# Attention ahead of two MLPs: pairs of heads taken two at a time, scores of both, then transpositions and value products of both

## The chip, the cores and the metric

One core of a Trainium2 chip runs the whole kernel. The metric is device time in microseconds (us) of one launch. The engines of the core work side by side and are tied by semaphores: TensorE (PE; PEld is its weight load), VectorE (DVE), ScalarE (ACT), GpSimd (POOL), and SyncE (SP), which issues the DMAs. PSUM has eight banks of 512 f32 per partition; TensorE writes there.

## The reference

```python
# q, k, v: (2, 8, 768, 64); 4 sink positions, a window of 128
scores = q @ k.T / 8;  keep = (pos_k < 4) | ((0 <= pos_q - pos_k) & (pos_q - pos_k < 128))
a = softmax(where(keep, scores, -1e9))
x = (a @ v), heads side by side                    # 1536 x 512
h = x @ w_in;   g = P(h) / (Q(|h|) + 1e-6)         # P, Q: polynomials with coefficients moe_a, moe_b
y = g @ w_out                                      # 512 -> 2048 -> 512
r = relu(y @ w2_in);  out = (r * r) @ w2_out
```

## The kernel before, in words

**Tiles and pairs.** The 1536 tokens are 12 tiles of 128 (NB = 12; six per batch entry). A tile's eight heads are four pairs (PAIRS = 4), so there are 48 pairs (PAIRS_ALL); pair p belongs to tile i = p // 4. A tile sees its own block of keys and the block before; the first tile of a batch entry (i = 0 and 6) has only its own. The tiles from the third of a batch entry on (FAR: i = 2 to 5 and 8 to 11) also see the four sink keys from afar, and their sinks are weighed apart.

**What happens to a pair.** `scores(p)` on TensorE: three products for each of the two heads (high and low halves of q and k), each over 64 rows, the two heads in the two halves of the array (line 448). `mask_scores` on VectorE (line 852) adds the mask, writes the result to p_sb and finds the row maximum. `exp_pair` on ScalarE (line 655). `turn_p` on TensorE transposes each 128x128 block into a PSUM bank (line 473). `copy_turned` on ScalarE copies that to pt_sb (line 663). `weigh_values` on TensorE multiplies with v (line 497) into one of two output banks, a bank for each half tile.

**What happens to a tile.** `turn_sinks` transposes p_cat, the sink columns of P (line 506); p_cat's high part is a ScalarE copy (line 707), its low part a subtraction on VectorE (line 904). `weigh_sinks` adds the sinks' products (line 516). `normalise`, once per half tile, on VectorE (lines 827 to 833) writes xn. `turn_x` transposes xn (line 524); ScalarE copies it from PSUM as x_hi (line 713), and VectorE subtracts to get x_lo (line 910). x_hi and x_lo are the first MLP's input.

**The order.** Each engine has its own loop over slots s = 0 to 54, with slot s = 4i + g. In slot s TensorE does scores(s), turn_p(s - 3), weigh_values(s - 4); turn_x of tile i - 2 in slots with g = 2, turn_sinks in those with g = 2, weigh_sinks in those with g = 3. The first four slots also hold `keep_busy` matmuls on zeros. The first four up-projections, `up(0, 0..3)` (line 557), stand in slots 49, 50, 52 and 53. Behind the loop down- and up-projections alternate (lines 575, 557, 597) to the end, `down1_tile(0)` first.

**Banks.** Scores use three banks (S_RING = 3): scores(p) waits until the mask of one head of pair p - 1 has been made. The transposed outputs of turn_p, turn_x and turn_sinks take turns in three banks (T_BANKS; near the end two, T_BANKS_LATE). Whoever writes such a bank waits, through `t_bank`, until its last content has been read: by ScalarE for P and the sinks, by VectorE's x_lo for xn.

**GpSimd** makes the high and low halves of k and q for the tiles from 1 on (lines 357 to 368, k_hi, k_lo, q_hi, q_lo) and, behind each tile's, those of two weight tiles (lines 412, 414). TensorE waits for k_split and q_split at a tile's first scores. FREE is the number of out-projection tiles that are split before the scores are done; the memory of the others is shared with the attention's tiles. SP's queue holds the loads of k, q, v and the weights in one written order; the load of v waits for value products. At slot 6 VectorE splits vs_sb, the sinks' values (line 916), once ScalarE has cast them (slot 5).

Of the kernel before, what the change touches and what calls it, by code (L numbers as in the profile page):

```python
# [20 lines left out]
def sink_attention_two_mlps(nc: bass.Bass, n_sink, q_f, k_f, v_t, v_sink, w_in_1, w_out_1,  # L21
# [4 lines left out]
    ACT = mybir.ActivationFunctionType  # L26
# [26 lines left out]
    SLOTS = PAIRS_ALL + 7  # L53
    QB = 2
    PB = 2
    SR = HEADS * NS
    RAWS = 4

    ctx = ExitStack()
    with ctx:  # L60
# [30 lines left out]
        ident = sb("ident", [128, 128], scope=att)  # L91
        mask = sb("mask", [128, 6, 2, SEG], bf16, scope=att)
        p_sb = sb("p_sb", [128, PB, HEADS, 2, SEG], scope=att)
        pt_sb = sb("pt_sb", [128, 2, 2, 2, BLK], scope=att)
        p_cat = sb("p_cat", [128, 3, SR], f32r, scope=att)
        pst_sb = sb("pst_sb", [3 * SR, BLK], f32r, scope=att)
        nmax = sb("nmax", [128, PB, HEADS], scope=att)
# [8 lines left out]
        g_hi = sb("g_hi", [128, 2, CH], f32r)  # L106
        g_lo = sb("g_lo", [128, 2, CH], f32r)
        wo = sb("wo", [128, FT, 2, DM], f32r)
        FREE = 3
        AHEAD = 2  # L110

        def wo_hi(f):
# [5 lines left out]
        ps = ctx.enter_context(nc.psum_tensor("ps", [128, 8, 512], f32))  # L118


        S_BANK, S_RING = 5, 3
        T_BANKS, T_BANKS_LATE = (0, 1, 4), (0, 1)
        O_BANK, O_RING = 2, 2

        H_BANK, H_RING = 4, 4
# [105 lines left out]
        FAR = [i for i in range(NB) if i % NT >= 2]  # L231


        X_SLOTS = [PAIRS * (i + 2) + 2 for i in range(NB - 1)] + [PAIRS * (NB + 1) + 1]


        t_order = []
        for s in range(SLOTS):
            i, g = divmod(s, PAIRS)
            if 3 <= s < PAIRS_ALL + 3:  # L240
                t_order.append(("p", s - 3))
            if s in X_SLOTS:
                t_order.append(("x", X_SLOTS.index(s)))
            if g == 2 and i - 1 in FAR:
                t_order.append(("s", FAR.index(i - 1)))

        T_PLACE, T_LAST = {}, {}
        turn = 0
        for kind, k in t_order:
            banks = T_BANKS if kind == "p" and k < PAIRS_ALL - 3 or kind == "x" and k < NB - 3 or kind == "s" and k < len(FAR) - 1 else T_BANKS_LATE  # L250
            bank = banks[turn % len(banks)]
            turn += 1
            T_PLACE[kind, k] = bank, T_LAST.get(bank)
            T_LAST[bank] = kind, k

# [172 lines left out]
        def _(pe):  # L428
# [49 lines left out]
            def weigh_values(p):  # L478
                i, g = divmod(p, PAIRS)
                half = p // 2  # L480
                bank = O_BANK + half % O_RING
                slots = window(i)[1]
                pe.wait_ge(pt_ready, p + 1)
                if g == 0:
                    pe.wait_ge(v_in[i % KB], 16 * (i // KB + 1))
                    if i == 0:
                        pe.wait_ge(zeros_ready, 1)
                if half >= O_RING and p % 2 == 0:
                    pe.wait_ge(xn_ready, half - O_RING + 1)
                for a in range(2):  # L490
                    h = 2 * g + a
                    c = (h % 4) * VD
                    for j, slot in enumerate(slots):
                        end = i not in FAR and h % 4 == 3 and j == len(slots) - 1

                        own_and_spare = flat[:, bank * CH + c:bank * CH + c + 2 * (4 * VD - c)].rearrange("p (j k) -> p j k", j=2)[:, :, 0:D + 1]
                        last = nc.tensor.matmul(own_and_spare, pt_sb[:, p % 2, a, j, :], v_sb[:, slot, h:h + 2, 0:D + 1],  # L497
                                                start=(h % 4 == 0 and j == 0), stop=end, skip_group_check=True)
                last.then_inc(pv_done, 1)

# [101 lines left out]
                last.then_inc(down2, 1)  # L602


            FIRST_UPS = [PAIRS_ALL + 1, PAIRS_ALL + 2, PAIRS_ALL + 4, PAIRS_ALL + 5]
            pe.wait_ge(idle_ready, 1)
            keep_busy(18, O_BANK)
            for s in range(SLOTS):
# [5 lines left out]
                if 3 <= s < PAIRS_ALL + 3:  # L614
# [12 lines left out]

            LEAD = H_RING
# [14 lines left out]
        def _(act):  # L643
# [13 lines left out]
            def copy_turned(p):  # L657
                i = p // PAIRS
                n = len(window(i)[1])
                act.wait_ge(p_turned, p + 1)  # L660
                if p >= 2:
                    act.wait_ge(pv_done, p - 1)
                nc.scalar.activation(pt_sb[:, p % 2, :, 0:n, :],
                                     ps[:, t_place("p", p)[0], :].rearrange("p (a j n) -> p a j n", a=2, j=2)[:, :, 0:n, :],
                                     ACT.Copy).then_inc(pt_ready, 1)

# [26 lines left out]
            for s in range(SLOTS):  # L693
                i, g = divmod(s, PAIRS)
                if 3 <= s < PAIRS_ALL + 3:
                    copy_turned(s - 3)
                if s < PAIRS_ALL:
                    exp_pair(s)
                if s == PAIRS_ALL + 2:
                    head(0)  # L700
                if g == 0 and i - 1 in FAR:

                    k, own = FAR.index(i - 1), window(i - 1)[2]
# [1 line left out]
                    if k >= 1:  # L705
# [4 lines left out]
                if s in X_SLOTS:  # L710
                    x = X_SLOTS.index(s)
                    act.wait_ge(xt_done, x + 1)
                    nc.scalar.activation(x_hi[:, :, x * BLK:(x + 1) * BLK],
                                         ps[:, t_place("x", x)[0], :].rearrange("p (c n) -> p c n", c=KT),
                                         ACT.Copy).then_inc(xa_hi, 1)
# [6 lines left out]
                if s == 5:  # L722
# [82 lines left out]
        def _(dve):  # L805
# [84 lines left out]
            for s in range(SLOTS):  # L890
# [15 lines left out]
                if s - 1 in X_SLOTS:  # L906
                    x = X_SLOTS.index(s - 1)
                    dve.wait_ge(xa_hi, x + 1)
                    tok = slice(x * BLK, (x + 1) * BLK)
                    nc.vector.tensor_tensor(x_lo[:, :, tok], ps[:, t_place("x", x)[0], :].rearrange("p (c n) -> p c n", c=KT),  # L910
                                            fl(x_hi[:, :, tok]), ALU.subtract).then_inc(xa_lo, 1)
# [8 lines left out]
                if s == PAIRS_ALL + 2:  # L920
                    make_q(0)
                    make_p(0)
                if s == PAIRS_ALL + 3:
                    finish_g(0)

            def split_g(n):
# [95 lines left out]
```

## Time and profile before

| what | value |
|---|---|
| three runs | 646.59, 646.58, 647.20 us; median 646.59 |
| the profiled execution's own time | 643.8 us |
| its span, first to last instruction | 642.1 us, 8757 instructions |
| busy: PE, DVE, ACT, POOL | 633.6 us (99%), 386.2 (60%), 325.4 (51%), 177.0 (28%) |
| last scores begin | 103.09 us |
| first down-projection begins | 125.17 us |

The span is measured on the chip from the first to the last instruction of one profiled execution; its time includes what lies around that. TensorE's ends are modelled, so its busy time overlaps a little and starts are the safer reading.

### The profile page before, as it was taken

The numbers are of one execution on the slowest core, as the hardware profiler recorded it, in microseconds if no ns is written. First come the engines' busy times: TensorE is split into PE (matmuls) and PEld (weight loads), VectorE is DVE, ScalarE is ACT, GpSimd is POOL, SyncE is SP. The second block draws the span as 40 slices with busy tenths as digits, with TensorE's granted clock in tenths as the row PEclk, the third lists the DMA queues.
The fourth block names the chain that finished last, engine by engine and source line by source line (L and its number), as shares of the span: only waits on it lengthen the run. The fifth ranks groups of instructions, "written<-read, shape, count | busy, mean of one in ns | idle before, by whom it ended". The sixth has DMA issues, their size and how long they took to land.

```text
span 642.1 us, 8757 instructions
## 1 busy us (share of the span) xinstructions
PE 633.6 (99%) x3230; PEld 527.4 (82%) x3230; DVE 386.2 (60%) x744; ACT 325.4 (51%) x592; POOL 177.0 (28%) x190
## 2 busy tenths in 40 slices
PE   9899998999999999999999999999999999999997
PEld 7788887888888888888888888888888888888886
DVE  4656654799997999887999856444332222222222
ACT  5776775688875777666777632222222222222212
POOL 8999971122300000000000468885200000000000
PEclk9999999999999999999999999999999999999999
DMA  7444533021110000000000123331010000010001
GB/s 202 130 147 140 169 112 100 4 63 50 51 33 1 0 2 1 1 1 0 2 0 2 49 69 97 98 99 50 1 65 1 1 0 1 0 67 0 2 0 66
DMA packets 27739, 30.08 MB, mean 47 GB/s; under 512 B 14640, under 2 KB 15152, under 8 KB 27696
## 3 DMA queue, kind: packets, MB, share of 16 engines
q1 hardware_dynamic: 27696, 29.52, 15.0%
q8 instruction: 26, 0.43, 0.3%
q14 instruction: 17, 0.14, 0.1%
HBM read 26.36 MB, written 3.15 MB: 46 GB/s over the span
## 4 chain that ended last, share of the span: by engine, by line
PE 95%; POOL 2%; DVE 2%; DMA 1%; issue 0%; ACT 0%; SPq 0%; POOLq 0%
PE ps L557 40%; PE ps L575 20%; PE ps L597 20%; PE ps L497 6%; PE ps L473 3%; PE ps L448 3%; PE ps L524 1%; DMA k_raw<-in_k_f_dram 1%; POOL q_lo L368 1%; POOL k_lo L359 0%; POOL vs_f L385 0%; DVE x_lo L910 0%; DVE xn L833 0%; SPq L293 0%; PE ps L516 0%
## 5 line engine op out<-in xcount | busy, mean ns | idle before, releaser
L557 PE MATMUL ps<-x_hi,wi_hi 128*128 128x512 f32 x384 | 150.1, 391 | 0.0
L557 PE MATMUL ps<-x_hi,wi_lo 128*128 128x512 f32 x384 | 150.0, 391 | 0.0
L557 PE MATMUL ps<-x_lo,wi_hi 128*128 128x512 f32 x384 | 149.4, 389 | 0.0
L953 DVE TENSOR_TENSOR g_lo<-pv,g_hi 128x512 fp32r<-128x512 f32 x48 | 36.3, 757 | 172.1 <-ACT g_hi L780 172.1
L780 ACT ACTIVATE g_hi<-pv 128x512 fp32r<-128x512 f32 x48 | 30.4, 633 | 198.3 <-PE ps L597 190.4
L575 PE MATMUL ps<-g_hi,wo 128*128 128x512 f32 x384 | 126.7, 391 | 0.0
L597 PE MATMUL ps<-wo,g_hi 128*128 128x512 f32 x384 | 126.0, 390 | 0.0
L557 PEld LDWEIGHTS ps<-x_lo,wi_hi 128*128 128x128 f32 x384 | 72.5, 189 | 15.3
L575 PEld LDWEIGHTS ps<-g_hi,wo 128*128 128x128 f32 x384 | 72.1, 188 | 15.6 <-issue 0.7
L557 PEld LDWEIGHTS ps<-x_hi,wi_lo 128*128 128x128 f32 x384 | 72.1, 188 | 15.1
L597 PEld LDWEIGHTS ps<-wo,g_hi 128*128 128x128 f32 x384 | 72.1, 188 | 15.0
L557 PEld LDWEIGHTS ps<-x_hi,wi_hi 128*128 128x128 f32 x384 | 72.1, 188 | 14.8
L575 PE MATMUL ps<-g_lo,wo 128*128 128x512 f32 x192 | 74.7, 389 | 0.0
L597 PE MATMUL ps<-wo,g_lo 128*128 128x512 f32 x192 | 74.7, 389 | 0.0
L412 POOL TENSOR_SCALAR wi_hi<-raw 128x512 fp32r<-128x512 f32 x32 | 19.9, 622 | 192.5 <-PE ps L575 185.2
L852 DVE CUSTOM_DVE_ANT_0 p_sb<-ps,mask 128x264 f32<-128x264 f32 (+1 forms) x96 | 35.4, 406 | 36.8 <-PE ps L448 36.8
L414 POOL TENSOR_TENSOR wo<-raw,wo 128x512 fp32r<-128x512 f32 x32 | 43.0, 1344 | 41.2 <-DVE g_lo L928 39.5
L738 ACT ACTIVATE g_hi<-pv 128x512 fp32r<-128x512 f32 x48 | 30.4, 633 | 46.8 <-DVE pv L887 28.2
L497 PE MATMUL ps<-v_sb,pt_sb 128*128 128x130 f32 x352 | 47.6, 276 | 0.6 <-DVE xn L833 0.5
L414 POOL TENSOR_TENSOR wi_lo<-raw,wi_hi 128x512 fp32r<-128x512 f32 x32 | 47.0, 1469 | 2.7
L949 DVE TENSOR_TENSOR pv<-qs 128x512 f32<-128x512 f32 x48 | 47.2, 982 | 0.0
L497 PEld LDWEIGHTS ps<-v_sb,pt_sb 128*128 128x128 f32 x352 | 43.1, 191 | 1.5 <-issue 1.4
(81 smaller groups left out, 889.4 us busy)
## 6 DMA issues: line engine op xcount, KB each, us to landing
raw<-in_w_in_dram SPq DMA_DIRECT2D x32, 256.0 KB, 2.9
raw<-in_w_out_dram SPq DMA_DIRECT2D x32, 256.0 KB, 2.6
v_sb<-in_v_t_dram SPq DMA_DIRECT2D x12, 256.0 KB, 3.2
out_dram<-raw SPq DMA_DIRECT2D x12, 256.0 KB, 2.3
k_raw<-in_k_f_dram SPq DMA_DIRECT2D x11, 264.0 KB, 4.3
q_raw<-in_q_f_dram SPq DMA_DIRECT2D x11, 256.0 KB, 4.4
k_raw<-in_k_f_dram SPq DMA_DIRECT2D x2, 132.0 KB, 2.5
q_raw<-in_q_f_dram SPq DMA_DIRECT2D x2, 128.0 KB, 2.3
```

Of the source, the lines that this page charges most:

```text
L412: nc.gpsimd.tensor_scalar(hi, raw[:, n % RAWS, :], 1.0, 0.0, ALU.mult, ALU.add).then_inc(w_hi, 1)
L414: nc.gpsimd.tensor_tensor(lo, raw[:, n % RAWS, :], fl(hi), ALU.subtract).then_inc(w_lo, 1)
L448: last = nc.tensor.matmul(ps[:, bank, 0:len(slots) * cols].rearrange("p (j k) -> p j k", k=cols), qq[rows, i % QB, g, :], kk[rows, blocks, ...
L497: last = nc.tensor.matmul(own_and_spare, pt_sb[:, p % 2, a, j, :], v_sb[:, slot, h:h + 2, 0:D + 1], start=(h % 4 == 0 and j == 0), stop=en ...
L557: last = nc.tensor.matmul(ps[:, bank, :], wt[:, f, w], xt[:, d, t], start=(k == 0), stop=(k == 3 * KT - 1))
L575: last = nc.tensor.matmul(ps[:, j, :], wt[:, w], gt[:, n % 2, :], start=(f == 0 and k == 0), stop=(f == FT - 1 and k == 2))
L597: last = nc.tensor.matmul(ps[:, j, :], gt[:, n % 2, g], wt, start=(f == 0 and k == 0), stop=(f == FT - 1 and k == 2))
L738: nc.scalar.activation(g_hi[:, n % 2, :], pv[:, n % 2, :], ACT.Copy).then_inc(ghi_done, 1)
L780: nc.scalar.activation(g_hi[:, n % 2, :], pv[:, n % 2, :], ACT.Copy).then_inc(ghi2_done, 1)
L852: nc.vector.tensor_tensor_reduce(out=p_sb[:, i % PB, h].rearrange("p j k -> p (j k)")[:, 0:n], in0=ps[:, s_bank(2 * p + a), 0:n], in1=mask ...
L949: nc.vector.tensor_tensor(pv[:, n % 2, :], r, r, ALU.mult).then_inc(sq2_done, 1)
L953: nc.vector.tensor_tensor(g_lo[:, n % 2, :], pv[:, n % 2, :], fl(g_hi[:, n % 2, :]), ALU.subtract).then_inc(glo2_done, 1)
```

## The change

The loops of TensorE, ScalarE and VectorE now step by two slots. In a group (slots s and s + 1, s even) TensorE does scores(s), scores(s + 1); then turn_p of pairs s - 2 and s - 1; then weigh_values of pairs s - 4 and s - 3; turn_sinks and turn_x at the end of a tile's first group, weigh_sinks at the end of its second. Scores get four banks (4 to 7), transposed outputs two (0 and 1): even pairs and sinks bank 0, odd pairs and xn bank 1. pt_sb has four places in place of two, and FREE is 2. ScalarE and VectorE take the same work in groups; VectorE does x_lo first in a group and both normalisations of a tile together ahead of the masks, and the split of vs_sb moves from slot 6 to slot 8. The first up-projections stand in the groups of slots 48 (two of them, the first ahead of the transpositions), 50 and 52.

```diff
+    PTB = 4
-        pt_sb = sb("pt_sb", [128, 2, 2, 2, BLK], scope=att)
+        pt_sb = sb("pt_sb", [128, PTB, 2, 2, BLK], scope=att)
-        FREE = 3
+        FREE = 2
-        S_BANK, S_RING = 5, 3
-        T_BANKS, T_BANKS_LATE = (0, 1, 4), (0, 1)
+        S_BANK, S_RING = 4, 4
+        T_BANKS = (0, 1)
-        X_SLOTS = [PAIRS * (i + 2) + 2 for i in range(NB - 1)] + [PAIRS * (NB + 1) + 1]
+        X_SLOTS = [PAIRS * (i + 2) for i in range(NB)]
...
+            bank = {"p": k % 2, "s": 0, "x": 1}[kind]
...
# TensorE
-            for s in range(SLOTS):
+            for s in range(0, SLOTS, 2):
                 i, g = divmod(s, PAIRS)
                 if s < PAIRS_ALL:
                     scores(s)
+                    scores(s + 1)
+                if s == PAIRS_ALL:
+                    up(0, 0)
                 if s < 4:
-                    keep_busy(5, O_BANK)
-                if 3 <= s < PAIRS_ALL + 3:
-                    turn_p(s - 3)
-                if 4 <= s < PAIRS_ALL + 4:
-                    weigh_values(s - 4)
+                    keep_busy(10 if s == 0 else 5, O_BANK)
+                for p in (s - 2, s - 1):
+                    if 0 <= p < PAIRS_ALL:
+                        turn_p(p)
+                for p in (s - 4, s - 3):
+                    if 0 <= p < PAIRS_ALL:
+                        weigh_values(p)
+                if g == 0 and i - 1 in FAR:
+                    turn_sinks(FAR.index(i - 1))
                 if s in X_SLOTS:
                     turn_x(X_SLOTS.index(s))
                 if g == 2 and i - 1 in FAR:
-                    turn_sinks(FAR.index(i - 1))
-                if g == 3 and i - 1 in FAR:
                     weigh_sinks(FAR.index(i - 1))
-                if s in FIRST_UPS:
-                    up(0, FIRST_UPS.index(s))
+                if s in (PAIRS_ALL, PAIRS_ALL + 2, PAIRS_ALL + 4):
+                    up(0, (s - PAIRS_ALL) // 2 + 1)
...
# ScalarE, in a group: p_cat (g == 0), pst_sb (g == 2), x_hi, two copies, two exp_pair
-                if p >= 2:
-                    act.wait_ge(pv_done, p - 1)
+                if p >= PTB:
+                    act.wait_ge(pv_done, p - PTB + 1)
...
+                if s - 2 in X_SLOTS:
+                    x = X_SLOTS.index(s - 2)
...
+                for p in (s - 2, s - 1):
+                    if 0 <= p < PAIRS_ALL:
+                        copy_turned(p)
+                if s < PAIRS_ALL:
+                    exp_pair(s)
+                    exp_pair(s + 1)
...
# VectorE, in a group
+                if s - 2 in X_SLOTS:
...                                                           # x_lo
-                if g == 0 and i >= 2:
+                if g == 0 and 2 <= i <= NB + 1:
                     normalise(2 * (i - 2))
+                    normalise(2 * (i - 2) + 1)
                 if s < PAIRS_ALL:
                     mask_scores(s)
-                if (g == 1 and 2 <= i <= NB) or (g == 0 and i == NB + 1):
-                    normalise(2 * (i - 2) + 1)
-                if g == 1 and i - 1 in FAR:
+                    mask_scores(s + 1)
+                if g == 0 and i - 1 in FAR:                   # p_cat's low part
...
-                if s == 6:
+                if s == 8:                                    # the split of vs_sb
...
-                if s == PAIRS_ALL + 2:
+                if s == PAIRS_ALL:
                     make_q(0)
                     make_p(0)
-                if s == PAIRS_ALL + 3:
+                if s == PAIRS_ALL + 2:
                     finish_g(0)
```

## Rows read from the trace of the kernel before

**Rows 1.** The page of the profile: span, and TensorE's granted clock in 40 slices.

```profile
span 642.1 us, 8757 instructions
...
PEclk9999999999999999999999999999999999999999
```

**Rows 2.** The chain of waits in order of time: start, length (us), what.

```profile
36.49 0.56 PE ps L448 x4
...
45.45 0.57 PE ps L448 x5
...
73.07 0.90 PE ps L497 x8
...
76.01 0.44 PE ps L524 x4
...
125.17 2.97 PE ps L575 x12
```

**Rows 3.** Timeline of GpSimd: start, length, what, idle before it.

```profile
16.63 2.14 POOL L368 TENSOR_TENSOR q_lo<-q_raw,q_hi 128x512 fp32r<-128x512 f32 x1
...
25.31 1.28 POOL L368 TENSOR_TENSOR q_lo<-q_raw,q_hi 128x512 fp32r<-128x512 f32 x1
...
31.18 1.31 POOL L359 TENSOR_TENSOR k_lo<-k_raw,k_hi 128x528 fp32r<-128x528 f32 x1
...
33.16 1.28 POOL L368 TENSOR_TENSOR q_lo<-q_raw,q_hi 128x512 fp32r<-128x512 f32 x1
```

**Rows 4.** Timeline of TensorE: start of tile 2, and behind the last scores.

```profile
18.88 0.39 PE L448 MATMUL ps<-k_hi,q_hi 64*128 64x264 f32 x2 [1.71 <-POOL q_lo L368]
...
105.31 0.63 PE L473 MATMUL ps<-ident,p_sb 128*128 128x128 f32 x4 [1.58 <-DVE x_lo L910]
```

**Rows 5.** Timeline of TensorE, one pair in tile 8, and the next pair's start.

```profile
71.85 0.39 PE L448 MATMUL ps<-k_hi,q_hi 64*128 64x264 f32 x2
72.08 0.28 PE L448 MATMUL ps<-k_hi,q_lo 64*128 64x264 f32 x2
72.20 0.28 PE L448 MATMUL ps<-k_lo,q_hi 64*128 64x264 f32 x2
72.42 0.66 PE L473 MATMUL ps<-ident,p_sb 128*128 128x128 f32 x4
72.91 1.06 PE L497 MATMUL ps<-v_sb,pt_sb 128*128 128x130 f32 x8
73.90 0.39 PE L448 MATMUL ps<-k_hi,q_hi 64*128 64x264 f32 x2
```

**Rows 6.** Table by stretches: busy us of PE, PEld, DVE, ACT, POOL; PEclk; DMA.

```profile
69.40:78.40 9.00, 8.86 (x77) 7.55 (x76) 5.49 (x25) 6.60 (x15) 8.59 (x9) 1.00 0.53 148
103.60:125.10 21.50, 19.38 (x121) 16.44 (x117) 11.06 (x29) 10.74 (x22) 1.89 (x2) 1.00 0.04 13
```

**Rows 7.** Timeline of VectorE: tile 1, tile 3 and tile 8.

```profile
15.97 1.68 DVE L916 TENSOR_TENSOR vs_sb<-vs_f,vs_sb 32x1056 fp32r<-32x1056 f32 x1 [0.38 <-ACT vs_sb L724]
...
31.64 0.90 DVE L904 TENSOR_TENSOR p_cat<-p_sb,p_cat 128x32 fp32r<-128x32 f32 x1
...
72.53 0.43 DVE L852 CUSTOM_DVE_ANT_0 p_sb<-ps,mask 128x264 f32<-128x264 f32 x1 [1.18 <-PE ps L448]
...
73.24 0.16 DVE L827 TENSOR_SCALAR den<-ps 128x4 f32<-128x4 f32 x1
...
73.64 0.42 DVE L833 TENSOR_TENSOR xn<-ps,den 128x256 f32<-128x256 f32 x1
```

**Rows 8.** Groups of instructions by line: busy us, mean ns, idle before and releaser.

```profile
L910 DVE TENSOR_TENSOR x_lo<-ps,x_hi 128x512 fp32r<-128x512 f32 x12 | 8.2, 687 | 1.4 <-ACT x_hi L713 1.4
...
L904 DVE TENSOR_TENSOR p_cat<-p_sb,p_cat 128x32 fp32r<-128x32 f32 x8 | 3.6, 450 | 0.0
```

**Rows 9.** Timeline of ScalarE, the same pair of tile 8.

```profile
73.11 0.60 ACT L663 ACTIVATE pt_sb<-ps 128x512 f32<-128x512 f32 x1 [1.02 <-PE ps L473]
73.61 0.91 ACT L655 ACTIVATE p_sb<-p_sb,nmax 128x264 f32<-128x264 f32 x2
```

More of the change, by code:

```diff
@@ L231, in sink_attention_two_mlps @@
         FAR = [i for i in range(NB) if i % NT >= 2]
-        X_SLOTS = [PAIRS * (i + 2) + 2 for i in range(NB - 1)] + [PAIRS * (NB + 1) + 1]
+        X_SLOTS = [PAIRS * (i + 2) for i in range(NB)]
         t_order = []
-        for s in range(SLOTS):
+        for s in range(0, SLOTS, 2):
             i, g = divmod(s, PAIRS)
-            if 3 <= s < PAIRS_ALL + 3:
-                t_order.append(("p", s - 3))
+            for p in (s - 2, s - 1):
+                if 0 <= p < PAIRS_ALL:
+                    t_order.append(("p", p))
+            if g == 0 and i - 1 in FAR:
+                t_order.append(("s", FAR.index(i - 1)))
             if s in X_SLOTS:
                 t_order.append(("x", X_SLOTS.index(s)))
-            if g == 2 and i - 1 in FAR:
-                t_order.append(("s", FAR.index(i - 1)))
         T_PLACE, T_LAST = {}, {}
-        turn = 0
         for kind, k in t_order:
-            banks = T_BANKS if kind == "p" and k < PAIRS_ALL - 3 or kind == "x" and k < NB - 3 or kind == "s" and k < len(FAR) - 1 else T_BANKS_LATE
-            bank = banks[turn % len(banks)]
-            turn += 1
+            bank = {"p": k % 2, "s": 0, "x": 1}[kind]
             T_PLACE[kind, k] = bank, T_LAST.get(bank)
@@ L496, in weigh_values @@
                         own_and_spare = flat[:, bank * CH + c:bank * CH + c + 2 * (4 * VD - c)].rearrange("p (j k) -> p j k", j=2)[:, :, 0:D + 1]
-                        last = nc.tensor.matmul(own_and_spare, pt_sb[:, p % 2, a, j, :], v_sb[:, slot, h:h + 2, 0:D + 1],
+                        last = nc.tensor.matmul(own_and_spare, pt_sb[:, p % PTB, a, j, :], v_sb[:, slot, h:h + 2, 0:D + 1],
                                                 start=(h % 4 == 0 and j == 0), stop=end, skip_group_check=True)
@@ L602, in down2_tile @@
                 last.then_inc(down2, 1)
-            FIRST_UPS = [PAIRS_ALL + 1, PAIRS_ALL + 2, PAIRS_ALL + 4, PAIRS_ALL + 5]
             pe.wait_ge(idle_ready, 1)
             keep_busy(18, O_BANK)
-            for s in range(SLOTS):
+            for s in range(0, SLOTS, 2):
                 i, g = divmod(s, PAIRS)
@@ L660, in copy_turned @@
                 act.wait_ge(p_turned, p + 1)
-                if p >= 2:
-                    act.wait_ge(pv_done, p - 1)
-                nc.scalar.activation(pt_sb[:, p % 2, :, 0:n, :],
+                if p >= PTB:
+                    act.wait_ge(pv_done, p - PTB + 1)
+                nc.scalar.activation(pt_sb[:, p % PTB, :, 0:n, :],
                                      ps[:, t_place("p", p)[0], :].rearrange("p (a j n) -> p a j n", a=2, j=2)[:, :, 0:n, :],
@@ L691, in invert @@
                 nc.scalar.activation(qa[:, u, :], qa[:, u, :], ACT.Exp, scale=-1.0).then_inc(r0_done, 1)
-            for s in range(SLOTS):
+            for s in range(0, SLOTS, 2):
                 i, g = divmod(s, PAIRS)
[L695 to L698, printed above, removed]
-                if s == PAIRS_ALL + 2:
-                    head(0)
                 if g == 0 and i - 1 in FAR:
@@ L709, in _ @@
                                          ACT.Copy).then_inc(ps_cast, 1)
[L710 to L715, printed above, removed]
                 if g == 2 and i - 1 in FAR:
@@ L721, in _ @@
                     nc.scalar.activation(pst_sb[:], ps[0:3 * SR, t_place("s", k)[0], 0:BLK], ACT.Copy).then_inc(pst_ready, 1)
-                if s == 5:
+                if s - 2 in X_SLOTS:
+                    x = X_SLOTS.index(s - 2)
+                    act.wait_ge(xt_done, x + 1)
+                    nc.scalar.activation(x_hi[:, :, x * BLK:(x + 1) * BLK],
+                                         ps[:, t_place("x", x)[0], :].rearrange("p (c n) -> p c n", c=KT),
+                                         ACT.Copy).then_inc(xa_hi, 1)
+                for p in (s - 2, s - 1):
+                    if 0 <= p < PAIRS_ALL:
+                        copy_turned(p)
+                if s < PAIRS_ALL:
+                    exp_pair(s)
+                    exp_pair(s + 1)
+                if s == 6:
                     act.wait_ge(vs_ready, VS_STEPS)
@@ L888, in finish_g @@
                                                op0=ALU.add, op1=ALU.mult).then_inc(g_done, 1)
-            for s in range(SLOTS):
+            for s in range(0, SLOTS, 2):
                 i, g = divmod(s, PAIRS)
-                if g == 0 and i >= 2:
+                if s - 2 in X_SLOTS:
+                    x = X_SLOTS.index(s - 2)
+                    dve.wait_ge(xa_hi, x + 1)
+                    tok = slice(x * BLK, (x + 1) * BLK)
+                    nc.vector.tensor_tensor(x_lo[:, :, tok], ps[:, t_place("x", x)[0], :].rearrange("p (c n) -> p c n", c=KT),
+                                            fl(x_hi[:, :, tok]), ALU.subtract).then_inc(xa_lo, 1)
+                if g == 0 and 2 <= i <= NB + 1:
                     normalise(2 * (i - 2))
+                    normalise(2 * (i - 2) + 1)
                 if s < PAIRS_ALL:
                     mask_scores(s)
-                if (g == 1 and 2 <= i <= NB) or (g == 0 and i == NB + 1):
-                    normalise(2 * (i - 2) + 1)
-                if g == 1 and i - 1 in FAR:
+                    mask_scores(s + 1)
+                if g == 0 and i - 1 in FAR:
                     k, own = FAR.index(i - 1), window(i - 1)[2]
@@ L905, in _ @@
                                             fl(p_cat[:, 0, :]).rearrange("p (h n) -> p h n", n=NS), ALU.subtract).then_inc(ps_ready, 1)
[L906 to L911, printed above, removed]
-                if s == 6:
+                if s == 8:
                     dve.wait_ge(vs_cast, 1)
@@ L919, in _ @@
                     nc.vector.tensor_scalar(cf[:, 0:4], coef[:, 0:4], -1.0, None, ALU.mult).then_inc(cf_ready, 1)
-                if s == PAIRS_ALL + 2:
+                if s == PAIRS_ALL:
                     make_q(0)
                     make_p(0)
-                if s == PAIRS_ALL + 3:
+                if s == PAIRS_ALL + 2:
                     finish_g(0)
```

2 lines of the change are left out of this document (1 added, 1 removed).

## The prediction, made blind

> **What bounds it now.** I read the page first. TensorE is busy nearly throughout the span of 642.1 us, at full granted clock in every slice [rows 1], so only its order of work and its waits can matter. The chain of waits in order of time then cuts the span in two. From 125.17 us on, up- and down-projections alternate without a gap to the end [rows 2]; the change touches nothing there, and its end follows the first down-projection at a fixed distance (642.1 - 125.17 = 516.9 us). What can move is that 125.17: the attention part plus the first four up-projections. Its beginning is set by GpSimd: TensorE starts the scores of tile 2 at 18.88, when GpSimd's split q_lo of that tile, begun at 16.63, has ended: a wait of 1.71 [rows 3, 4]. From there on the chain is TensorE's own work almost alone, 8.96 us a tile (36.49 to 45.45 [rows 2]). So three things count: the pair's cost on TensorE, its few waits, and GpSimd's start.
>
> The timeline of TensorE shows the pair: 71.85 to 73.90, 2.05 us [rows 5]. Scores 0.57 (to 72.42), transpositions 0.49 (to 72.91), value products 0.99. Inside the scores a step of two heads takes 0.12 (72.08 to 72.20), but the first takes 0.23 and the last 0.22 until the transposition begins: changing between half-height score matmuls and full-height ones costs. Eight value products stand in the chain with 0.90 [rows 2], so 0.09 more is lost before the next scores. The table by stretches gives TensorE's idle time: 0.14 us in tile 8, 2.12 between the last scores and the first down-projection, the longest a wait of 1.58 for x_lo [rows 4, 6].
>
> **The change, part by part.** *Grouping.* The second pair of a group now continues each kind of work: scores 3 x 0.12 = 0.35, four transpositions 0.44 (what turn_x takes in the chain behind value products [rows 2]), eight value products 0.90; 1.69 in place of 2.05, so 0.36 saved. From tile 2 on there are 20 groups: 7.1 us. Bounds: 0.09 a group if only the gap ahead of the scores goes (1.8 us), 0.36 above. I take the upper end, since the steps of 0.12 and the four transpositions are in the trace with just the predecessor that they will have.
>
> *Start.* GpSimd's q_lo of tile 2 took 2.14 us, the next 1.28 [rows 3]. VectorE's split of vs_sb (line 916, both inputs in SBUF) ran beside it, 15.97 to 17.65 [rows 7]. The diff moves that split to slot 8, behind masks that need tile 2's scores. So q_lo ends at 17.9 and TensorE starts tile 2 at 18.0: 0.86 earlier. By then it has done turn_p(5) too, which before came after the wait: 0.44 more. The idle matmuls dropped (20 to 15) stand ahead of this wait and cost nothing. The 0.86 returns to GpSimd's next weights, so q_lo of tile 3 is ready as before at 25.31 + 1.28 = 26.6, while TensorE would come at about 18.0 + 8.6 - 0.7 + 0.2 = 26.1 (8.96 less one transposition of 0.11 and two products of 0.12, since tile 2 has no sinks to do; two groups' saving; one of the new waits below): a wait of 0.5. Later GpSimd needs 7.85 us a tile (q_lo from 25.31 to 33.16) [rows 3], less than TensorE's 8.25 (8.96 - 0.72), and isn't met again.
>
> *Waits that go.* The 0.14 and 2.12 [rows 6]. At the end the new order gives TensorE up(0,0) while the last masks and exponentials finish, and up(0,1), up(0,2) cover the last sinks and normalisations, so I count all 2.26 as gone; if half stays, 1.1 less. The last link (turn_x of tile 11, its two copies, make_q, split_g, down) is as before.
>
> *New waits.* I lay out a first group (slot 4i) of a tile with sinks, from its scores at 0, in durations of TensorE [rows 2, 5]: scores to 0.92, transpositions to 1.85, sixteen value products to 3.64, turn_sinks to 3.75, turn_x to 4.19, next group at 4.28. VectorE does both normalisations first (0.75 each: 73.24 to 73.64, and 0.42 of which the next instruction hides 0.07) and two masks (0.71 each, 72.53 to 73.24 [rows 7]): 2.92. Then comes the p_cat subtraction, which turn_sinks needs; its weights would load at 3.53, so with 0.12 for the signal it is late if the subtraction takes over 0.49. The mean of the eight is 0.45 [rows 8], but one took 0.90 and ended at 32.54, just behind GpSimd's instruction of 31.18 to 32.49 [rows 3, 7]. I take it that the subtraction waits for the rest of GpSimd's current instruction; GpSimd is busy in 8.59 of 9.00 us [rows 6], two thirds of it in instructions of 1.3, the rest in ones of 0.62, so the mean excess over 0.49 is 0.2. Six tiles find GpSimd at work: 1.2 us. Bounds: none, and 6 x (0.90 - 0.49) = 2.5. The Trainium skill (SBUF — State Buffer, section Who interferes with whom) says that a VectorE instruction with two SBUF inputs and a GpSimd one that reads SBUF shut each other out for a whole instruction. By that rule the sum holds these 1.2 us, by the mean of the row it holds none; the one long instance agrees with the rule.
>
> In the second group, turn_p of its odd pair writes bank 1, in which turn_x has just left the transposed output, and t_bank makes it wait for x_lo. Its result can be read at 3.75 + 0.69 = 4.44 (as 72.42 to 73.11 [rows 5, 9]); ScalarE is free at 4.5 (two copies of P from 1.6, 0.50 each, 73.11 to 73.61; two pairs of exponentials at 0.91 less the overlap of 0.08; 0.2 for pst_sb). Copy 0.60, x_lo 0.69 [rows 8]: 5.79, signal 5.91. TensorE would load that transposition's weights at 4.28 + 0.92 + 0.38 = 5.58. Late by 0.33, of which some 0.08 is hidden by the load that it pays anyway: 0.25 in eight tiles with full windows, 2.0. Tile 6 (scores of 128 columns, half of the second group's transpositions): 0.5. Tile 7, with half the value products, reaches it at 4.1 while ScalarE's copy can only start at 3.6: 0.9. Together 3.4; bounds none, and the 1.58 of [rows 4] each time.
>
> *Hidden.* Four score banks: scores(s+1) asks for masks of pair s-1, a whole group old. pt_sb with four places: copy_turned asks for products four pairs back, done in the group before. FREE 3 to 2: one out-projection tile fewer is split early; it is then split after the last scores, in GpSimd's idle time, and down-projection 2 needs it 10 us later; without that cover it costs GpSimd's 1.9 us once. ScalarE does about 6.6 us of work a tile [rows 6], which fits into 8.25, and isn't the limit; its exponentials of a group end some 1 us before their transposition. The loads of v wait in SP's queue for value products at the same place of a tile, with k, q and weights behind them; as TensorE is earlier, so are they.
>
> *Sum:* -0.86 - 0.44 - 7.1 - 2.26 + 0.5 + 1.2 + 3.4 = -5.6 us. The first down-projection starts near 119.6, the span is 636.5, that execution's time 638.2 for 643.8. The runs' median lies 2.8 above the profiled time; I put the 5.6 on it: 646.6 - 5.6 = 641.0.
>
> **Rivals.** *The waits are hidden* (0.18): x_lo and p_cat come sooner than laid out, since VectorE does x_lo first in its group. Then up to 5.1 us more: 635.9 to 639. Against it: the chain turn_x, x_hi, x_lo is three serial links of 0.6 each and TensorE has only 1.8 us of other work for it.
>
> *The change of kind isn't what costs* (0.12): only 0.09 a group is saved, 1.8 in place of 7.1, and the new waits eat the rest: 646.3, no difference. For it: the rows are starts, and ends are modelled. Against it: the same matmul kind shows 0.12 inside and 0.23 at the edges in pair after pair.
>
> *Slower: bank 1 held by x* (0.09). Before, transpositions had three banks until late; the one long wait of the trace (1.58 for x_lo) came where two were left [rows 4]. If each of ten tiles waits that long, that is 15.8 for the 3.4 counted: 641.0 + 12.4 = 653.4. It decides from 0.9 us a tile on ((5.6 + 3.4) / 10). For it: it is the same wait in the same bank. Against it: there TensorE's own scores and VectorE's masks (0.71) stood ahead of x_lo, and both now stand elsewhere.
>
> *Slower through the clock* (0.03). The granted clock is at its full level, 2.4 GHz, in all slices [rows 1], though TensorE waits 1.71 us ahead of tile 2 [rows 4]; in the new order I put this wait at some 2 us (grouping and the dropped idle matmuls lengthen it, the earlier q_lo shortens it). A fall to the lower level, 1.2 GHz, during tile 2 would at most double its 8.3 us: 649. No row here shows that level. The Trainium skill (TensorE: Matmul & The Clock Gate, section PE-mode transpose) says that transpositions don't count as activity for the clock in the way matmuls do, and this change puts them next to each other; by that the risk would be larger in all groups, but in the trace 0.49 of every 2.05 is transposition at full clock.
>
> **Numbers.** Forecast 0.58, with its own range 639 to 644 (waits doubled or half gone, half of the end's wait staying); hidden waits 0.18, no saving 0.12, bank 1 0.09, clock 0.03. A measurement of this kernel tells about 0.2% (1.3 us) from no change. Faster: 0.58 + 0.18 + 0.04 (of the no-saving case, for a saving in between) = 0.80; same 0.08; slower 0.09 + 0.03 = 0.12. The range takes in most of the hidden waits and reaches up to just under the no-saving time: 637.5 to 645.8.
>
> **What would show it.** TensorE's timeline after: twelve score matmuls in 0.92, groups of 4.3 and 4.0 in turn, tile pitch 8.4 to 8.8 for 8.96; tile 2's scores at 18.0; q_lo 1.28 there; waits of TensorE for x_lo about 0.3 once a tile, for p_cat in some; first down-projection near 119.6; clock full. I am wrong if the score block of two pairs takes 1.1, if x_lo waits exceed 0.9, or if VectorE falls behind in first groups so that masks, not x_lo, end the waits.

## The result and the profile after

The changed kernel takes 636.88 us (median of four runs, 636.67 to 637.33); four runs of the kernel before beside it gave 646.59 (643.81 to 647.20). The ratio is 0.9861, 95% interval 0.9839 to 0.9883: faster by 1.4%. I had forecast 641.0, range 637.5 to 645.8: the sign was right, the time lies 0.6 us below the range. Of the two profiled executions, 643.81 became 636.67 and the span of 642.1 became 635.0: 7.1 us, where the sum said 5.6. The medians lie 9.7 apart; the other 2.6 us are what experiments 5, 9 and 10 are about.

The chain of waits after (start, length, what) answers to [rows 2]: the four up-projections, and the first down-projection at 118.02 for 125.17, which is the whole 7.1 us.

```profile
2.67 4.05 DMA k_raw<-in_k_f_dram
...
16.56 2.02 issue
...
101.36 2.73 PE ps L556 x12
...
107.30 2.75 PE ps L556 x12
...
112.08 2.73 PE ps L556 x12
...
115.25 2.77 PE ps L556 x12
118.02 2.96 PE ps L574 x12
```

TensorE's timeline, one tile after (start, length, what), answers to [rows 5]:

```profile
75.49 0.39 PE L447 MATMUL ps<-k_hi,q_hi 64*128 64x264 f32 x2
75.72 0.28 PE L447 MATMUL ps<-k_hi,q_lo 64*128 64x264 f32 x2
...
76.21 0.28 PE L447 MATMUL ps<-k_lo,q_hi 64*128 64x264 f32 x2
76.42 1.09 PE L472 MATMUL ps<-ident,p_sb 128*128 128x128 f32 x8
77.35 1.95 PE L496 MATMUL ps<-v_sb,pt_sb 128*128 128x130 f32 x16
79.14 0.27 PE L505 MATMUL ps<-ident,p_cat 128*96 128x128 f32 x1
79.25 0.60 PE L523 MATMUL ps<-ident,xn 128*128 128x128 f32 x4
79.78 0.39 PE L447 MATMUL ps<-k_hi,q_hi 64*128 64x264 f32 x2
...
80.71 1.26 PE L472 MATMUL ps<-ident,p_sb 128*128 128x128 f32 x8
81.81 1.95 PE L496 MATMUL ps<-v_sb,pt_sb 128*128 128x130 f32 x16
83.52 0.49 PE L515 MATMUL ps<-vs_sb,pst_sb 96*128 96x264 f32 x2
83.94 0.39 PE L447 MATMUL ps<-k_hi,q_hi 64*128 64x264 f32 x2
```

Read the starts. Scores of two pairs take 0.93 (75.49 to 76.42), eight transpositions 0.93, sixteen value products 1.79, as laid out; the dear edges (0.23 from the first score step to the next, 0.21 behind the last) come once for two pairs. The tile is 8.45 us long, for 8.96. In the second group the eight transpositions take 1.10 (80.71 to 81.81): 0.17 is the wait for x_lo, in small steps that show as no idle time.

The waits of TensorE that do show (idle time and releaser in brackets):

```profile
18.58 0.39 PE L447 MATMUL ps<-k_hi,q_hi 64*128 64x264 f32 x2 [2.36 <-issue]
...
27.27 0.39 PE L447 MATMUL ps<-k_hi,q_hi 64*128 64x264 f32 x2 [0.53 <-issue]
...
58.42 0.41 PE L472 MATMUL ps<-ident,p_sb 128*128 128x128 f32 x2 [0.32 <-DVE x_lo L901]
...
65.83 0.63 PE L472 MATMUL ps<-ident,p_sb 128*128 128x128 f32 x4 [0.61 <-DVE x_lo L901]
...
87.99 0.31 PE L505 MATMUL ps<-ident,p_cat 128*96 128x128 f32 x1 [0.25 <-DVE p_cat L915]
```

The first two are tiles 2 and 3 waiting for GpSimd. The profile names no releaser there ("issue"), but each starts 0.10 us behind the end of GpSimd's q_lo of that tile (18.48 and 27.17, below). Behind the last scores there is no wait: in the table by stretches (columns as in [rows 6]) PE is busy without a gap, where [rows 6] had 2.12 us idle.

```profile
69.40:78.40 9.00, 9.00 (x87) 8.23 (x86) 5.81 (x28) 7.22 (x17) 8.67 (x10) 1.00 0.61 176
101.00:119.00 18.00, 18.00 (x108) 15.49 (x107) 10.76 (x25) 10.15 (x20) 0.86 (x2) 1.00 0.06 15
```

The start, in GpSimd's timeline (answers to [rows 3]): q_lo of tile 2 takes 1.26 for 2.14, and the 2.15 has moved to a weight.

```profile
17.22 1.26 POOL L367 TENSOR_TENSOR q_lo<-q_raw,q_hi 128x512 fp32r<-128x512 f32 x1
...
21.09 2.15 POOL L413 TENSOR_TENSOR wi_lo<-raw,wi_hi 128x512 fp32r<-128x512 f32 x1
...
25.91 1.26 POOL L367 TENSOR_TENSOR q_lo<-q_raw,q_hi 128x512 fp32r<-128x512 f32 x1
...
86.58 1.31 POOL L358 TENSOR_TENSOR k_lo<-k_raw,k_hi 128x528 fp32r<-128x528 f32 x1
```

VectorE's, beside these (answers to [rows 7]): the split of vs_sb beside the slow weight, and the one p_cat subtraction that made TensorE wait. It ends at 87.94, just behind GpSimd's instruction (87.89).

```profile
20.78 1.33 DVE L921 TENSOR_TENSOR vs_sb<-vs_f,vs_sb 32x1056 fp32r<-32x1056 f32 x1
...
86.82 1.12 DVE L915 TENSOR_TENSOR p_cat<-p_sb,p_cat 128x32 fp32r<-128x32 f32 x1
```

### The profile page after: what moved, and what is told of

Read it like the earlier page. It is cut to its first block, busy times and chain, and to the rows that moved or that the text cites. A ratio compares the mean times of both kernels' runs of the same rounds, so it can differ in the third digit from the quotient of the medians.

```text
span 635.0 us, 8748 instructions
## 1 busy us (share of the span) xinstructions
PE 625.8 (99%) x3225; PEld 524.5 (83%) x3225; DVE 383.6 (60%) x744; ACT 325.6 (51%) x593; POOL 176.4 (28%) x189
## 4 chain that ended last, share of the span: by engine, by line
PE 95%; POOL 1%; issue 1%; DVE 1%; DMA 1%; ACT 1%; SPq 0%; POOLq 0%; DVEq 0%
PE ps L556 41%; PE ps L574 21%; PE ps L596 21%; PE ps L496 5%; PE ps L472 3%; PE ps L447 2%; PE ps L523 1%; DMA k_raw<-in_k_f_dram 1%; POOL k_lo L358 0%; POOL vs_f L384 0%; PE ps L515 0%; SPq L292 0%; ACT p_sb L658 0%; DVE x_lo L901 0%; POOL q_lo L367 0%
## 5 line engine op out<-in xcount | busy, mean ns | idle before, releaser
L496 PE MATMUL ps<-v_sb,pt_sb 128*128 128x130 f32 x352 | 43.3, 275 | 0.0
L574 PEld LDWEIGHTS ps<-g_lo,wo 128*128 128x128 f32 x192 | 36.2, 189 | 7.7
L596 PEld LDWEIGHTS ps<-wo,g_lo 128*128 128x128 f32 x192 | 36.2, 189 | 7.6
```

Source lines behind the costliest of these rows:

```text
L496: last = nc.tensor.matmul(own_and_spare, pt_sb[:, p % PTB, a, j, :], v_sb[:, slot, h:h + 2, 0:D + 1], start=(h % 4 == 0 and j == 0), stop= ...
L574: last = nc.tensor.matmul(ps[:, j, :], wt[:, w], gt[:, n % 2, :], start=(f == 0 and k == 0), stop=(f == FT - 1 and k == 2))
L596: last = nc.tensor.matmul(ps[:, j, :], gt[:, n % 2, g], wt, start=(f == 0 and k == 0), stop=(f == FT - 1 and k == 2))
```

## Experiments

Times are medians. The kernel before, run beside each batch, gave 646.35 (experiments 1 to 4), 646.01 (5 to 8) and 645.58 (9 to 12).

**1. TensorE's order alone put back to single pairs.**

```
-  scores(s); scores(s + 1); turn_p(s - 2), turn_p(s - 1); weigh_values(s - 4), weigh_values(s - 3)
+  for u in (s, s + 1): scores(u); turn_p(u - 2); weigh_values(u - 4)
```

> The changed kernel with TensorE's order alone put back to one pair at a time (scores of a pair, a turn, a weighing; twice per group); banks, buffers and the order on the other engines stay as changed. Theory (the saving is the two changes between half-height and full-height matmuls that a group no longer has, 0.36 us a group over 20 to 24 groups): slower by 7.1 to 8.6 us less the x_lo waits, which this order covers (about 0.17 us a tile in eight tiles, more in tiles 6 and 7): +5 to +8 us, near 643. Rival (the saving is waits and emptied idle stretches, the change of kind costs only 0.09 us a group): +1.8 us at most, and with the x_lo waits covered about 0 or below, near 636.

Measured: 645.13 us, +8.25 to the changed kernel. Tile 2 starts as in the changed kernel (18.54 for 18.58), the first down-projection 8.65 later (126.62 for 117.97 in the timelines). All ten runs have a mean clock of 0.999 or 1.0. Its TensorE timeline:

```profile
33.54 0.63 PE L472 MATMUL ps<-ident,p_sb 128*128 128x128 f32 x4 [0.51 <-ACT pst_sb L710]
...
37.28 0.39 PE L447 MATMUL ps<-k_hi,q_hi 64*128 64x264 f32 x2
...
37.84 0.66 PE L472 MATMUL ps<-ident,p_sb 128*128 128x128 f32 x4
38.33 1.06 PE L496 MATMUL ps<-v_sb,pt_sb 128*128 128x130 f32 x8
39.32 0.39 PE L447 MATMUL ps<-k_hi,q_hi 64*128 64x264 f32 x2
```

The pair is back at 2.04 us, in the steps of [rows 5]. A tile takes 9.56 (37.28 to 46.84), 1.10 more: 0.72 for two groups' edges, 0.55 for a new wait for pst_sb in tiles with sinks, less the 0.17 for x_lo, which goes. So 0.36 a group is the price of the order, and the rival of 0.09 falls. The waits for pst_sb, 3.5 us over seven tiles, I hadn't foreseen; without them the run would stand near the lower end of what I expected, not 0.25 above the upper.

**2. Scores in twos, but turn, weigh, turn, weigh.**

```
   scores(s); scores(s + 1)
+  for u in (s, s + 1): turn_p(u - 2); weigh_values(u - 4)
```

> The changed kernel with the scores of two pairs still together, but turn, weigh, turn, weigh behind them. Both are full-height. Theory (only the change between half and full height costs): the five blocks of a group cost no more than the three, and the second turn comes about 0.9 us later, so the x_lo waits go (about 0.17 us in eight tiles, 0.2 in another two, 0.5 in tile 6, 0.8 in tile 7, 2.9 in all): -1.5 to -2.9 us, 634.0 to 635.4. Rival (every change of the kind of work costs alike: 0.36 us over the three that a group lost is 0.12 us each): two more changes in each of 24 groups are +5.8 us, less the 2.9 of the waits: about +3 us, 640.

Measured: 636.94 us, no difference to the changed kernel. Neither sum came out as a time. The trace tells the two apart: from 45.64 to 54.15 a tile takes 8.51, of which 0.20 is a wait for pst_sb; without it 8.31, and the changed kernel's 8.46 without its x_lo wait is 8.29. So changing between transpositions and value products, both over all rows, costs nothing that the starts show, and only the edges of the half-height scores do. The x_lo waits went as expected, but for 0.23 in tile 7; pst_sb (0.2 to 0.3) and once p_cat (0.47) took their place. Its profiled execution shows something else, in the table by stretches (PEclk is the third number from the end):

```profile
18.40:19.40 1.00, 0.87 (x12) 0.82 (x12) 0.20 (x1) 0.56 (x1) 0.92 (x3) 1.00 1.15 360
19.40:22.40 3.00, 3.00 (x18) 2.94 (x16) 2.63 (x9) 0.60 (x1) 2.92 (x3) 0.57 0.77 262
22.40:23.40 1.00, 1.00 (x8) 1.00 (x7) 0.00 (x0) 0.49 (x1) 1.00 (x2) 0.59 0.01 2
23.40:30.00 6.60, 6.60 (x67) 6.02 (x66) 4.22 (x20) 5.45 (x14) 6.27 (x8) 1.00 0.03 7
```

Behind its wait of 2.35 us ahead of tile 2 the granted clock falls to 0.5 (1.2 GHz) for 3 to 4 us (the means of 0.57 and 0.59 take in the edges of the fall), and tile 2's first group takes 5.83 us for 4.17.

**3. x_lo behind the masks on VectorE** (its block moved below the two `mask_scores`).

> The changed kernel with x_lo on VectorE moved behind the two pairs' masks of its group, so that transposition bank 1 comes free about 1.8 us later (four masks of 0.45 us). Theory (a turn waits for the bank from about 0.5 us of lateness on, one for one): +1.3 to +1.6 us in ten tiles, +0.6 to +0.9 in tiles 6 and 7, +13 to +17 us in all, 650 to 654. Rival (the bank is no bound, the 0.17 us seen in the turns have another cause): within 1 us of the changed kernel.

Measured: 649.35 us, 12.5 above the changed kernel, and 1.0042 of the kernel before (1.0025 to 1.006). The transpositions of a second group now take 2.45 (34.83 to 37.28), with this row in it, and ten such turns stand in the trace:

```profile
36.82 0.63 PE L472 MATMUL ps<-ident,p_sb 128*128 128x128 f32 x4 [1.33 <-DVE x_lo L907]
```

The tile is 9.80 (44.19 to 53.99) for 8.46: 1.34 a tile, the lower end of what I expected, and the total is just under its range. In the tile of the row, x_lo begins 2.09 us into the group (35.99) for 0.79 in the changed kernel (32.35), 1.30 later, and the transpositions take 1.28 more (2.45 for 1.17). So bank 1 is a bound, one for one, and with x_lo this late the whole change would have been a small loss. That it isn't hangs on one line's place in VectorE's queue.

**4. GpSimd's splits of tile 2 ahead of vs_f; weights one tile later.**

```
             split_k(i); split_q(i)
+            if i == 2: (vs_f built here, no longer ahead of the loop)
-            while w < min(FT + FREE, 2 * (i - 1)):        # SP's loads alike
+            while w < min(FT + FREE, 2 * (i - 2)):
```

> The changed kernel with GpSimd's queue reordered at the start: vs_f is built behind the split of tile 2 instead of ahead of it (its cast moves to slot 8, its split to slot 10), and the weights' loads and splits come one tile later. Theory (tile 2's scores wait 2.36 us and tile 3's 0.53 us for GpSimd's splits, and nothing else is late behind them): the split of tile 2 ends near 16.4 instead of 18.5 us, -2.1 and -0.5 us, kept to the end: 634.0 to 634.8. Rival (k_raw or q_raw of tile 2 lands too late, or the gain is lost again at a later wait as 0.5 us was at tile 3): -0.8 us or less.

Measured: 634.64 us, 2.2 below the changed kernel (0.9824 of before, 0.9804 to 0.9845). Tile 2 starts at 16.66, 1.9 earlier, and the wait of tile 3 is gone. But the vs_sb cast, now ahead of tile 2's x_hi on ScalarE, makes a new one:

```profile
16.66 0.39 PE L448 MATMUL ps<-k_hi,q_hi 64*128 64x264 f32 x2 [0.60 <-issue]
...
23.29 0.63 PE L473 MATMUL ps<-ident,p_sb 128*128 128x128 f32 x4 [0.89 <-DVE x_lo L902]
```

**5. The kernel before, with idle matmuls in its two long waits.**

```
+  if s == 8:              wait masked >= 15; 13 idle matmuls
   scores(s)
+  if s == PAIRS_ALL - 1:  wait masked >= 94; 12 idle matmuls
```

> The kernel before, unchanged but for idle matmuls that fill two waits of TensorE: 13 ahead of tile 2's scores (a wait of 1.71 us in the trace) and 12 ahead of the transposition that waits 1.58 us for x_lo behind the last scores. They stand in the waits and move nothing. Theory (the granted clock falls to 0.50 for some 3 us after each of these two waits in most executions, costing about 1.5 us each; the profiled execution had neither): mean clock 0.999 to 1.0 in every run, and the median goes from 646.4 to 643.5 to 644.3. Rival (the 3.7 us between the fastest and the slowest run of before have another source): the median stays within 1 us of 646.4, with the same spread.

Measured: 644.48 us, 1.5 below its neighbours; mean clock 0.999 or 1.0 in all ten runs. Half a proof: the first filler waited for a mask behind the vs_sb split and put tile 2 off to 20.65 in the profile, so it cost time of its own. Experiment 9 mends that.

**6. The changed kernel, with 15 idle matmuls in its wait of 2.36 us** (ahead of `scores(8)`, as in 5).

> The changed kernel, unchanged but for 15 idle matmuls in TensorE's wait of 2.36 us ahead of tile 2's scores. Theory (that wait lets the clock fall in most runs; part of the loss is hidden by the wait of 0.53 us ahead of tile 3 and by waits for x_lo): mean clock 1.0 in every run, 636.2 to 636.8, so at most 0.6 us below the changed kernel's median. Rival (the clock doesn't depend on this wait): some runs keep 0.997, and the median stays.

Measured: 636.12 us (635.81 to 636.39), 0.76 below; clock 0.999 or 1.0 in all four runs. Of the changed kernel's own four runs only the profiled one had 1.0, the others 0.997. It is a little more than expected; GpSimd was also 0.5 us earlier in the profiled execution (tile 2 at 18.09), which would account for it. The two kernels were timed in different batches, and as ratios to the kernel before they are alike (0.986, 0.9841 to 0.988, for 0.9861). So the clock column shows what the filler does, and the 0.76 us is the weaker figure.

**7. The kernel before, with the changed kernel's numbers of banks only** (the transposed outputs still take turns in them, as before).

```
-  S_BANK, S_RING = 5, 3;  T_BANKS = (0, 1, 4)
+  S_BANK, S_RING = 4, 4;  T_BANKS = (0, 1)
```

> The kernel before in its own order, with the changed kernel's banks alone: four for scores, two for transpositions throughout. Theory (the banks are not what saves; two banks make the old order wait, since the turn behind turn_sinks takes the bank in which turn_x of the slot before still waits for x_lo): about 1.0 to 1.6 us more in each of seven tiles with sinks, +6 to +12 us: 652 to 658. Rival (the four score banks are the gain, the order is not): faster than before by 3 us or more.

Measured: 655.74 us, 1.0166 of before (1.0146 to 1.0187). Six rows like the second one here stand in tiles where the kernel before had no such wait; the first is the start of tile 2:

```profile
19.35 0.59 PE L448 MATMUL ps<-k_hi,q_hi 64*128 64x264 f32 x2 [2.89 <-issue]
...
39.66 0.63 PE L473 MATMUL ps<-ident,p_sb 128*128 128x128 f32 x4 [1.59 <-DVE x_lo L910]
```

Two transposition banks in the old order cost 1.3 to 1.6 us in such a tile. In the changed kernel the wait is 0.17. Taking scores in twos isn't what shrinks it, since experiment 1, with single pairs on TensorE and everything else as changed, has no wait for x_lo at all. What is left is the new order on the other engines, x_lo's place in VectorE's queue above all (experiment 3), the new slot of turn_x, and which outputs share a bank; these were not taken apart.

**8. Experiment 4, with the vs_sb cast and split a group later** (slots 10 and 12).

> The kernel with early splits, and vs_sb's cast and split each one group later (slots 10 and 12), so that the cast no longer stands ahead of tile 2's x_hi on ScalarE. Theory (the 0.89 us that tile 2's second group waits for x_lo there is the cast's 1.08 us): the wait falls to about 0.2, -0.7 us: 633.7 to 634.2. Rival (it comes back as a wait of p_cat or of tile 3 for GpSimd): within 0.2 us of 634.64.

Measured: 634.31 us (634.09 to 635.47). The 0.89 is gone (tile 2's second group takes 3.93 for 4.81); part came back, as a wait of 0.18 for p_cat in tile 4 among others. By the medians it is 0.33, less than the 0.7 expected, and the ranges of the two kernels' runs overlap; in the traces the first down-projection is 0.56 earlier.

**9. Experiment 5 mended** (14 masks instead of 15).

> The kernel before with the two groups of idle matmuls once more, the first now waiting for 14 masks instead of 15, so that it starts right behind pair 5's products and not behind VectorE's split of vs_sb, which put off tile 2 to 20.65 us in the run before. Theory (clock falls after the two waits are what separates the runs of before): mean clock 1.0 in every run, tile 2's scores near 18.9, median 643.4 to 644.0, that is 2.2 to 3 us below before. Rival: the median stays at 644.5 or above.

Measured: 643.96 us (643.27 to 644.48), 0.9976 of before (0.9961 to 0.999); clock 0.999 or 1.0 in all ten runs, tile 2 at 18.68. Adding 25 idle matmuls makes the kernel before 1.6 us faster than its neighbours' median. Which of the two fillers does it, these runs don't tell; experiment 10 bears on that.

**10. The kernel before once more, for a second profile.**

> The kernel before, unaltered, for a second profile of it. Theory: if this execution's mean clock is below 1.0, the table by stretches shows the granted clock at 0.5 for some 3 us behind tile 2's wait, behind the wait of 1.58 us for x_lo at the last scores, or both, and each costs 1.3 to 1.7 us against the first profile's starts. Rival: the falls lie elsewhere, or the starts differ by no more than 0.5 us.

Measured: 647.08 us, mean clock 0.995. TensorE's first row of tile 2:

```profile
19.21 0.59 PE L448 MATMUL ps<-k_hi,q_hi 64*128 64x264 f32 x2 [2.83 <-POOL q_lo L368]
```

The table by stretches of the same execution:

```profile
19.00:25.00 6.00, 5.79 (x29) 5.12 (x30) 1.75 (x10) 1.40 (x3) 5.75 (x8) 0.50 0.51 174
25.00:26.00 1.00, 1.00 (x9) 1.00 (x7) 0.52 (x2) 0.95 (x3) 0.92 (x2) 0.71 0.00 0
26.00:60.00 34.00, 34.00 (x304) 29.66 (x302) 19.96 (x89) 24.45 (x59) 30.63 (x33) 1.00 0.42 126
104.00:112.00 8.00, 5.96 (x54) 5.19 (x51) 3.73 (x16) 4.58 (x11) 1.89 (x2) 1.00 0.25 90
```

I had expected two falls, one at each wait. There is one, at tile 2, longer than in experiment 2 (about 7 us), and none at the last scores. It begins in the wait: from 18.75 to 19.00 the granted clock is at 0.50 already, while TensorE starts at 19.21. Tile 2 takes 11.50 us (19.21 to 30.71) for 8.59 in the first profile, and the 2.9 us stay to the end (first down-projection at 128.41 for 125.13 in the timelines).

**11. Experiment 8, and x_hi of tile 7 between the two pairs' exponentials.**

> The kernel with early splits (second form), and in tile 7 alone ScalarE casts x_hi between the exponentials of the two pairs instead of behind both. Theory (the wait of 0.60 us for x_lo there is x_hi standing behind 1.73 us of exponentials): the wait falls to 0.2 or less, -0.4 to -0.6 us: 633.7 to 633.9. Rival (the exponentials put off make the turn wait instead): within 0.2 us of 634.3.

Measured: 634.16 us (633.55 to 635.40; 0.9817 of before, 0.978 to 0.9853). The group in question takes 3.04 (63.40 to 66.44) for 3.64 and no longer waits. The median doesn't tell this from experiment 8: in its profiled run tile 2 began at 17.74 instead of 16.56, and x_lo (0.47) and p_cat (0.43) were waited for elsewhere.

**12. The vs_sb split back in slot 6.**

> The changed kernel with VectorE's split of vs_sb put back to slot 6, where it runs beside GpSimd's q_lo of tile 2. Theory (two instructions that both read two operands from SBUF shut each other out): q_lo takes 2.1 us instead of 1.26, tile 2's scores start 0.86 later (19.4 for 18.58), the longer wait again lets the clock fall, and tile 3 no longer waits for GpSimd. Rival (q_lo's 2.14 us in the kernel before had another cause, such as the loads): q_lo stays at 1.3.

Measured: 637.79 us, clock 0.997. It misses its aim: ScalarE's cast of vs_sb now ends too late, so the split starts at 18.56, behind q_lo (1.27), and meets the next weight:

```profile
19.09 2.15 POOL L413 TENSOR_TENSOR wi_lo<-raw,wi_hi 128x512 fp32r<-128x512 f32 x1
```

What follows is as good, though: the GpSimd instruction beside the vs_sb split is the slow one wherever the split stands. It is a subtraction of 2.14 (before), 2.15 (changed), 2.16 (experiment 4) and 2.15 here, for 1.27 alone; in the second profile of the kernel before (experiment 10) it is q_hi, with 1.63 for 0.62. In each of the fourteen traces one of GpSimd's early splits takes 0.9 to 1.1 us more than its kind, and it is the one that overlaps with vs_sb's. So the loads aren't the cause.

The same trace shows what a fall of the clock costs in the changed kernel: the starts of tile 2, of its second group and of tile 3 are here

```profile
18.52 0.39 PE L447 MATMUL ps<-k_hi,q_hi 64*128 64x264 f32 x2 [2.36 <-issue]
...
24.27 0.39 PE L447 MATMUL ps<-k_hi,q_hi 64*128 64x264 f32 x2
...
28.20 0.39 PE L447 MATMUL ps<-k_hi,q_hi 64*128 64x264 f32 x2
```

for 18.58, 22.75 and 27.27 in the changed kernel's profile, which has full clock.

## Why the prediction was right, and where it was off

| step | said | the traces show |
|---|---|---|
| tile 2 earlier | -0.86 | -0.30: q_lo took 1.26 as said, but k_raw of tile 1 landed 0.6 later (6.72 for 6.11) |
| turn_p(5) ahead of the wait | -0.44 | so ordered; it shows at the end, where four transpositions fewer are left |
| grouping, 20 groups | -7.1 | 0.36 a group (experiment 1): -7.2 |
| idle time that goes | -2.26 | all of it, and about 0.6 more behind the last tile's first scores |
| GpSimd at tile 3 | +0.5 | +0.53 |
| p_cat | +1.2 | about +0.4, one wait |
| x_lo | +3.4 | +2.9: 0.17 to 0.24 a tile, 0.52 in tile 6, 0.80 in tile 7 |

*The start.* The load of k_raw scatters: GpSimd's first split, which waits for it, begins at 5.58 to 6.56 in the five traces with the old order and at 6.09 to 7.07 in the nine others. Whether the change delays it is open.

*Grouping* was sized right. The Trainium skill (TensorEngine Tiling (Array Packing), section Tiling Modes) says that a change of the tiling mode drains TensorE, without a price; experiments 1 and 2 fit that and give a price, 0.36 us for a pair of scores that no longer stands alone, and nothing between kinds of the same height.

*Waits.* Both mechanisms were right and both were sized too high. For p_cat I took a mean over GpSimd's phases. In all six tiles in which GpSimd is at work the subtraction ends 0.03 to 0.05 us behind GpSimd's current instruction, as I had laid out, but five of them met a short rest (0.20 to 0.38 us) and one a long one (1.12). TensorE's 8.45 us a tile and GpSimd's 7.8 don't keep step, so which rest a tile meets is the luck of the execution: in experiment 12 the six took 0.22 to 1.29. The Trainium skill (SBUF — State Buffer, section Who interferes with whom) says that a VectorE instruction with two SBUF inputs and a GpSimd instruction that reads SBUF contend. The six rows agree, and so do the vs_sb splits.

*The end.* From tile 11's first scores to the first down-projection 28.80 us became 25.13, 3.67 less. My terms give 3.0 there (2.12 idle, 0.72 for two groups, 0.44 for turn_p(5), less 0.25 for x_lo). I counted only idle time that the table shows. By the starts the three waits behind the last scores cost 2.5 us, 0.4 more than the 2.12, since the ends from which idle time is counted are modelled; the rest, some 0.2, is open.

*The step that failed* is "The runs' median lies 2.8 above the profiled time; I put the 5.6 on it". It took this distance for a constant. It is the clock. Over the three batches nine runs of the kernel before had a mean clock of 1.0 and took 643.3 to 644.5 us, 23 had 0.997 (644.7 to 646.5) and 14 had 0.995 (646.5 to 647.3). With the waits filled all ten runs had full clock and 643.96. So the medians of before (645.58 to 646.59) hold 1.6 to 2.6 us of clock, its profiled execution none, and of the 4.1 us between forecast and median this step makes 2.6; the other 1.5 are the terms of the sum in the table. In the changed kernel the fall also comes, but costs less: in experiment 12, which shows it, tile 2's first group loses 1.6 us, and 0.6 of that returns at tile 3, where TensorE would have waited for GpSimd. Its own runs with 0.997 took 636.80 to 637.33, the one with full clock 636.67. With the waits filled on both sides it is 643.96 to 636.12, in two batches: 7.8 us, or 1.2%, and 7.1 between the two profiled executions at full clock. That much belongs to the order and the waits, the rest to the clock. I had the clock as a rival on the slower side only, and didn't ask whether the kernel before was already paying for it.

*Rivals.* The saving is neither the number of banks (experiment 7: a loss) nor a matter of waits alone (experiment 1). Bank 1 held by x decides as I said, if x_lo is late (experiment 3); the trace has it at 0.17. The clock rival came half true: three of the four runs have a mean clock of 0.997, and tile 2's wait is 2.36 us where I had put some 2, but these runs took 0.1 to 0.7 us more than the one at full clock, not 8.

## What to carry to other kernels

Put matmuls over half the rows next to each other, and look at the starts at their edges for what a change costs; a change between full-height kinds cost nothing here. When a ring of banks is cut, ask which slow reader holds one across the next use, and put that reader first in its queue. If runs of one kernel differ by more than the effect that you look for, read the mean granted clock of each before putting a sum on their median; a few idle matmuls in the longest wait may be worth as much as a reordering.

## What the runs showed that I had not expected

The granted clock fell to 0.5 at waits of TensorE of 2.35, 2.38, 2.36, 2.83 and 2.89 us ahead of tile 2 (experiments 2, 3, 12, 10 and 7); at one of 2.36 us (the changed kernel's profile) and one of 1.71 [rows 4] it didn't. It stayed down for 3 to 4 us in the first three and for about 7 in the other two, though TensorE was busy nearly all that time. In the first three the fall began 0.4 to 1.3 us behind the start of tile 2's scores, in the last two in the wait itself. The mean clocks of these executions are 0.997 for the shorter falls and 0.995 and 0.994 for the longer, so the groups of runs at 0.997 and 0.995 may be those with a short and with a long fall; only one run of the kernel before with a fall has a trace. The waits of 1.6 us in experiment 7's later tiles brought no fall, nor did the ten of 1.0 to 1.35 us in experiment 3. Where tile 2's wait was 0.20, 0.60 or 1.06 us, or none shows (experiments 1, 4, 8 and 11), all 23 runs had 0.999 or 1.0. Why executions with the same wait differ stays open.
